# Mixture-of-experts kernel: the last chunk's second layer in two layouts, with three row tiles turned and scattered between

**Profile.** How to read it: one execution, slowest core, us unless ns; L and a number is a source line. 1 busy time by engine, 2 the same in 40 slices (tenths; PEclk the granted TensorE clock), 3 DMA queues, 4 the chain that set the end, 5 groups by cost and what they waited for, 6 DMA issues and landing times.

```text
span 674.8 us, 11447 instructions
## 1 busy us (share of the span) xinstructions
PE 598.3 (89%) x4033; PEld 549.0 (81%) x4033; DVE 354.6 (53%) x670; ACT 261.3 (39%) x423; POOL 192.1 (28%) x220
## 2 busy tenths in 40 slices
PE   2699747999999999975469999999999999999993
PEld 2588527889888988843359999999999999999992
DVE  3588571576667666733823255453635536263511
ACT  2244601355445544538013334343433434343320
POOL 2000011211221221020054227254362735443252
PEclk9999957999999999978579999999999999999998
DMA  6967831796776677574041537455583745642111
GB/s 196 353 231 258 271 149 57 240 327 213 240 242 207 213 240 225 178 268 155 1 104 48 176 110 212 129 168 165 146 251 113 207 127 161 171 146 71 49 50 49
DMA packets 40667, 116.72 MB, mean 173 GB/s; under 512 B 10403, under 2 KB 11427, under 8 KB 39069
## 3 DMA queue, kind: packets, MB, share of 16 engines
q1 hardware_dynamic: 27222, 89.51, 41.5%
q0 software_dynamic: 11264, 26.25, 13.0%
q10 hardware_dynamic: 2154, 0.60, 0.4%
HBM read 100.78 MB, written 17.12 MB: 175 GB/s over the span
## 4 chain that ended last, share of the span: by engine, by line
PE 84%; DMA 5%; DVE 5%; ACT 2%; issue 2%; POOL 0%; SPq 0%; POOLq 0%; DVEq 0%; ACTq 0%
PE bank L834 12%; PE bank L835 12%; PE bank L836 12%; PE bank L873 7%; PE bank L874 7%; PE bank L875 7%; PE bank L855 4%; PE bank L854 4%; PE bank L853 4%; PE bank L810 3%; PE bank L710 2%; PE bank L820 2%; PE bank L703 2%; PE bank L690 2%; DMA mask<-pow_d 1%
## 5 line engine op out<-in xcount | busy, mean ns | idle before, releaser
L834 PE MATMUL bank<-xTh,W 128*128 128x224 f32 (+1 forms) x512 | 164.4, 321 | 2.5 <-DVE xTl L1165 2.5
L835 PE MATMUL bank<-xTl,W 128*128 128x224 f32 (+1 forms) x512 | 161.7, 316 | 0.0
L836 PE MATMUL bank<-xTh,W 128*128 128x224 f32 (+1 forms) x512 | 161.7, 316 | 0.0
L1171 DVE SCALAR_TENSOR_TENSOR hTl<-bank,hTh 128x224 fp32r<-128x224 f32 (+1 forms) x128 | 62.8, 491 | 138.1 <-ACT hTh L561 137.4
L561 ACT ACTIVATE hTh<-bank 128x224 fp32r<-128x224 f32 (+1 forms) x128 | 56.1, 438 | 165.8 <-PE bank L836 164.8
L834 PEld LDWEIGHTS bank<-xTh,W 128*128 128x128 f32 x512 | 99.1, 194 | 3.7 <-DVE xTl L1165 3.0
L835 PEld LDWEIGHTS bank<-xTl,W 128*128 128x128 f32 x512 | 99.2, 194 | 0.6
L836 PEld LDWEIGHTS bank<-xTh,W 128*128 128x128 f32 x512 | 98.9, 193 | 0.2
L873 PE MATMUL bank<-hTh,W 128*128 128x416 f32 x256 | 92.1, 360 | 0.0
L874 PE MATMUL bank<-hTl,W 128*128 128x416 f32 x256 | 89.8, 351 | 0.0
L875 PE MATMUL bank<-hTh,W 128*128 128x416 f32 x256 | 89.7, 350 | 0.0
(11 more groups left out here) (165 smaller groups left out, 829.4 us busy)
## 6 DMA issues: line engine op xcount, KB each, us to landing
raw<-moe_w_dram SPq DMA_DIRECT2D x64, 512.0 KB, 6.3
x_all<-moe_w_dram SPq DMA_DIRECT2D x64, 512.0 KB, 4.4
qkv<-att_in_dram SPq DMA_DIRECT2D x12, 1024.0 KB, 6.8
x_d<-x_all SPq DMA_DIRECT2D x12, 256.0 KB, 7.5
out_dram<-zeros SPq DMA_DIRECT2D x1, 3072.0 KB, 13.5
x_all<-x_d SPq DMA_DIRECT2D x12, 256.0 KB, 6.1
xrow<-x_d,picked_ids POOLq DMA_INDIRECT x36, 5.8
gate_row<-gates_d,picked_gate POOLq DMA_INDIRECT x32, 3.7
```

The lines of the kernel that those rows point to most:

```text
L834: pe.matmul(h, w1_at(0, k, j), xTh[:, k, 0:n], start=(k == 0), stop=False)
L835: pe.matmul(h, w1_at(0, k, j), xTl[:, k, 0:n], start=False, stop=False)
L836: last = pe.matmul(h, w1_at(1, k, j), xTh[:, k, 0:n], start=False, stop=(k == KD - 1))
L1171: nc.vector.scalar_tensor_tensor(out=hTl[:, j, 0:NC[s]], in0=h_ps[j % 3][:, 0:NC[s]], scalar=0.0, in1=hTh[:, j, 0:NC[s]], op0=ALU.max, op1 ...
```

**Starting point.**

| | us |
|---|---|
| median of 3 runs (lowest, highest) | 673.66 (668.58, 674.22) |
| the profiled execution, its own time | 676.59 |
| its span in the trace | 674.8 |
| TensorE busy in the span | 598.3 (89%) |
| VectorE busy | 354.6 (53%) |
| ScalarE busy | 261.3 (39%) |
| GpSimd busy | 192.1 (28%) |
| TensorE's share of the chain that ended last | 84% |

**Task.**

```python
h = np.maximum(x[mask] @ w1[e], 0.0)
out[mask] += top2_w[mask, k, None] * (h @ w2[e])
```

**Modification.** In the last chunk of stage 1, `second_cols` and the copies to `yT` take the first 312 rows (`BY_COLS`, three row tiles). The fourth row tile is computed by `last_rows` in row form: its 104 rows of `hTh` and `hTl` stand still, and 512 columns of the second matrix move, read as four pieces of 128 (`w2_across`). Its result goes to `banks[3]`. After every second of the eight k-steps, up to three times, `last_rows` issues the turning of one of the first three tiles. `add_out_rows` reads the fourth tile from `banks[3]`. The order of adds and scatters is the same.

```diff
+        BY_COLS = (RT[1] - 1) * TR[1]
+        last_ps = banks[3]
...
+        def w2_across(lo, k):
+
+            return W[:, 2 + lo, :].rearrange("p (d n) -> p d n", d=KD)[:, :, k * P:(k + 1) * P]
...
-            def keep_yt(g, d):
+            def keep_yt(g, d, n=NC[1]):
 
                 act.wait_ge(y_done[1], g * KD + (d + 1))
-                nc.scalar.copy(yT[:, d, 0:NC[1]], y_ps[d % 2][:, 0:NC[1]]).then_inc(yt_kept, 1)
+                nc.scalar.copy(yT[:, d, 0:n], y_ps[d % 2][:, 0:n]).then_inc(yt_kept, 1)
...
                 else:
-                    second_layer(1, last, lambda c: None, False)
+                    for d in range(KD):
+                        keep_yt(last, d, BY_COLS)
...
-            def second_cols(g, more):
-
-                n = NC[1]
+            def second_cols(g, more, n=NC[1]):
+
...
+            def last_rows(g):
+
+                y, rows = last_ps[0:TR[1], :], slice(BY_COLS, NC[1])
+                for k in range(KF):
+                    pe.matmul(y, hTh[:, k, rows], w2_across(0, k), start=(k == 0), stop=False)
+                    pe.matmul(y, hTh[:, k, rows], w2_across(1, k), start=False, stop=False)
+                    last = pe.matmul(y, hTl[:, k, rows], w2_across(0, k), start=False, stop=(k == KF - 1))
+                    if k % 2 and k // 2 < RT[1] - 1:
+                        turn_y(g, k // 2)
+                last.then_inc(y_turned, 1)
...
-                    second_cols(last, False)
-                    for r in range(RT[1]):
-                        turn_y(last, r)
+                    second_cols(last, False, BY_COLS)
+                    last_rows(last)
...
-            def add_out_rows(g, r):
+            def add_out_rows(g, r, at=None):
...
-                nc.vector.scalar_tensor_tensor(out=yrow[r][rows, :], in0=yrow_ps[r % 2][rows, :], scalar=gate_row[rows, r:r + 1],
+                nc.vector.scalar_tensor_tensor(out=yrow[r][rows, :], in0=(at or yrow_ps[r % 2])[rows, :], scalar=gate_row[rows, r:r + 1],
...
-                        add_out_rows(last, r)
+                        add_out_rows(last, r, last_ps if r == RT[1] - 1 else None)
```

**Estimate beforehand.** TensorE bounds the second layer, GpSimd's scatters the end. TensorE ends at 661.36 - 4.1 + 5.5 + 1.0 = 663.8 us; add and wait put the last scatter at 665.6, 3.0 us earlier: 670.7 us, range 667.5 to 673.8.

**After the run.** About level: a run takes 0.38% less time than it did.

Over 20 runs of each kernel, the changed kernel took 671.57 us in the median (665.42 to 674.7) and the kernel before 673.79 us (668.58 to 676.33). The ratio is 0.9962, 95% interval [0.9946, 0.9979]: 0.38% or 2.6 us faster, between 1.4 and 3.6 us. The two medians alone lie 2.2 us apart, inside that interval.

The account below looks back on a forecast made before the run.

Parts of the forecast that it names:

- TensorE does more, and finishes later: Last chunk's second layer: TensorE finishes the fourth tile at 663.8 us, against 661.36 before the change.
- the column-form matmuls: Last chunk's second layer: 96 matmuls save 0.043 us each, 4.1 us in all.
- the 24 matmuls of the fourth tile in row form: Last chunk's second layer: they start 0.23 us apart and add 5.5 us to TensorE.
- three turnings between them: Turnings of the first three tiles on TensorE: 0.32 us each, adding 1.0 us.
- The scatters pay for it: End of the kernel: the first three tiles' scatters overlap with TensorE, so the last scatter comes 3.0 us earlier.
- Two limits that agree: Start of the last scatter: 665.6 us by the fourth add, 665.5 us by GpSimd's scatters 1.32 us apart.
- The way to end slower: Fourth tile's row form: four-piece reads or waiting turnings make a step 0.39 us, TensorE 3.8 us later, kernel about 674.5 us.

**Why the prediction was right, point by point.**

The main cause of the 2.6 us: before the change, the last chunk's four scatters came one after another on GpSimd, 1.33 us apart, behind TensorE's last matmul of the second layer; with the change two of them start while TensorE still works and the third 0.5 us behind it, and only the fourth is left behind the fourth add. When the scatters alone were held until the fourth add, with everything on the other engines as changed, the tail (the time from the start of the last chunk's second layer to the end) rose from 28.64 to 32.76 us (31.53 before the change), and the kernel took 674.51 us beside 674.34 us for the kernel before.

**TensorE does more, and finishes later.** Forecast: the column-form matmuls (weights still, rows moving) save 4.1 us with 312 rows in place of 416; the 24 matmuls of the fourth tile in row form (rows still, weights moving) add 5.5, three turnings between them 1.0, together 2.4 us. Counted from the start of the second layer, the column form ended after 18.09 us before and after 13.71 now, 4.4 us saved; the row form with the turnings took 6.85 us (654.87 to 661.72), 6.5 forecast. Net 2.5 us later. The terms were off by 0.3 us each and cancelled, which is luck. The second one is the price of a turning: the prediction read 0.32 us, from a turning's start to the next matmul's, but the matmul behind that one is late too. In the rows that it read, the turning costs 238.98 - 238.13 - 2 x 0.23 = 0.39 us, and in the changed kernel 0.44 us.

**The scatters pay for it.** The prediction let the scatters of the first three tiles run while TensorE still works, so that only the fourth add and scatter stand behind TensorE. From the end of TensorE's matmuls to the start of the last scatter it was 668.61 - 661.36 = 7.25 us before and is 663.60 - 661.72 = 1.88 us now, 5.4 us less. 5.4 - 2.5 = 2.9 us, as read from the tail; 3.0 us was forecast. The forecast put the three turnings about 4.5, 2.8 and 1.4 us ahead of TensorE's end; its own terms give 4.8, 3.1 and 1.4, but only the last enters the sum. With the three turnings put behind all row-form matmuls, the row form kept, the tail was 31.95 us and the kernel 674.50 us: the layout alone brings nothing.

Once the scatters overlap, the layout does bring something. Row form needs no copy and no turning of the fourth tile. With that tile in column form, but with half its weight columns so that TensorE ended at nearly the same point (20.65 us into the tail, not 20.56), the last scatter started 2.87 us behind TensorE and not 1.88, and the tail was 29.73 us. So about 1.8 of the 2.9 us need no more than the overlap, and about 1.0 us comes from the missing copy and turning. The forecast sum has both, as it goes from the fourth tile's matmuls straight to its add, but the prediction does not name the second.

**Two limits that agree.** The prediction put the last scatter at 665.6 us by the fourth add and 665.5 us by the queue of scatters. Counted from the start of the second layer (643.27 us) it forecast 22.3 us, and 22.4 us came. The changed kernel's own trace only hints at which of the two holds (0.38 us between the third and the fourth scatter, where a queue that waits for nothing shows 0.30). Moving the second turning three matmuls and the third six matmuls forward left the last scatter where it was, with GpSimd idle 1.20 us ahead of it: it is the fourth add. The queue is close behind: with 16 of the 24 row-form matmuls left out (3.7 us of TensorE), only 1.58 us of the tail came back, and then the queue held.

**The way to end slower did not happen.** It feared 0.39 us for a row-form matmul whose moving side is in four pieces and whose turnings wait. The matmuls started 0.23 us apart, and no turning waited.

**What the prediction did not price** is the split without row form. With the fourth tile in column form too, 96 matmuls of 104 columns, and the same overlap, the tail was 34.59 us, 3.1 us worse than before the change. Such a matmul started every 0.11 us, though 312 columns take only 0.14; with 64 columns of weights in place of 128 (half of that tile's features left out) it was 0.06 us, the run with the tail of 29.73 us above. Of the 6.0 us between column form and row form, 5.0 are TensorE's and 1.0 the copy and the turning.

**The size in the whole kernel.** 670.7 us was forecast and 671.57 measured; the ratio gives 2.6 us [1.4, 3.6], the tail 2.9. The forecast range, 667.5 to 673.8 us, also holds the kernel before (673.66), so the time alone would not have told the mechanism from no change at all; the tail and the runs above do. The profiled spans differ by 5.0 us, of which 2.1 us lie ahead of the change: the eight profiled executions of this study began the last second layer between 638.64 and 644.54 us, and the code ahead of it is the same in all. In the profiles before and after, the gap opens between the two stages: matmuls there that wait for VectorE begin at 331.34 and 328.51 us.

**What to carry to other kernels.**

At the end of a kernel, ask what runs one piece after another on a slow engine once the fast one has stopped, and let all but the last piece start earlier; it can pay even if the fast engine's work grows, here by 2.5 us for 5.4 us less behind it. The gain ends at the first of two limits, the last piece's own chain or the queue, and a chain of waits names only one of them: compute both. When a tile is split off, price it in both layouts: here 24 matmuls of 512 columns cost 5.5 us and 96 of 104 columns 10.6 us, and the first also saved a copy and a turning at the end. Compare timings by the stretch that the change touches when the whole scatters by more than the effect.

**What the runs showed of the hardware.**

- In a row of TensorE matmuls of 104 moving columns with 128 columns of weights each, one started every 0.11 us at a granted clock of 1.00 (the upper level, 2.4 GHz), though the line through 416 columns (0.188 us) and 312 (0.143 us) gives 0.05; with 64 columns of weights it was 0.06 us. The Trainium skill, "TensorE: Matmul & The Clock Gate", section "LDWEIGHTS (loading the stationary operand)", states that a weight load takes the number of its columns divided by 1.2, in ns. By estimate from that formula it is 107 ns for 128 columns and 53 ns for 64. Both measured spacings agree; the profile's records of the single weight loads are longer, 0.19 and 0.14 us, and overlap one another.
- Turning one row tile (four matmuls of 128 moving columns with 104 columns of weights each) between row-form matmuls cost TensorE 0.44 us each time, 0.36 us up to the next matmul and 0.08 us behind it.
- A moving operand in four pieces of 128 columns, 4 KB apart on a partition, started as often as one piece of 512: 0.23 us either way.
- From the start of the last scatter to the end of the span it was 6.15 to 6.26 us in all eight profiled executions of this study, whether TensorE's granted clock had already fallen to 0.50 when the last scatter started or not, and whether GpSimd had been idle for 0.30 us or for 2.60 us before it.
